# First chunk's sums of x on GpSimd, differences one a group, and attention loads in fewer issues

### What does this kernel compute?

```python
keep = is_sink | in_window                       # key < 4, or 0 <= query - key < 128
a = np.exp(scores - np.max(scores, axis=-1, keepdims=True))
a = a / (np.sum(a, axis=-1, keepdims=True) + 1e-09)
attn_out = np.matmul(a, v)
x = np.ascontiguousarray(attn_out.transpose(0, 2, 1, 3)).reshape(B * S, H * D)
# first network
h = x @ w_in
x = (h * np.clip(h + 3.0, 0.0, 6.0) / 6.0) @ w_out
# second network
h = x @ w_in
out = (h * (1.0 / (1.0 + np.exp(-1.702 * h)))) @ w_out
```

### What was edited?

The seven sums of x for the first chunk go from VectorE's program to GpSimd's, at the same turns, behind GpSimd's work on weights. VectorE's twelve differences, of which eight stood two to a turn, get a turn each. Keys and queries of a unit are loaded in 2 issues and not 4, the values in 4 and not 7, and the first two pairs' down weights are loaded behind all attention loads. Before the second pair of blocks TensorE makes 1 warming matmul and not 3.

```diff
-    RAW_PARTS = [(i * QK // 4, (i + 1) * QK // 4) for i in range(4)]
-    RAW_LANDED, V_LANDED = 16 * len(RAW_PARTS), 16 * 7
+    RAW_PARTS = [(0, QK // 2), (QK // 2, QK)]
+    RAW_LANDED, V_LANDED = 16 * len(RAW_PARTS), 16 * 4
...
-                for lo in range(0, NB, NB // 2):
-                    part = slice(lo, lo + NB // 2)
-                    sp.dma_start(values[n % 2][:, part, :], blocks[:, part, :]).then_inc(v_loaded[n % 2], 16)
+                sp.dma_start(values[n % 2][:, :, :], blocks).then_inc(v_loaded[n % 2], 16)
...
-                for lo in range(0, 2 * NB, NB // 2):
-                    part = slice(lo, lo + NB // 2)
+                for lo in (0, NB):
+                    part = slice(lo, lo + NB)
...
-                elif n in (4, 5):
-                    load_down(0, n - 4)
                 load_values(n)
+            for p in range(2):
+                load_down(0, p)
...
         @block.gpsimd
...
+            def sum_first_x(*turns):
+                for turn in turns:
+                    into, lo, hi = FIRST_SUMS[turn]
+                    first_x_valid(pool, hi - 1)
...
+                    pool.tensor_tensor(x_sums[:, into, at, :], a, b, ALU.subtract).then_inc(first_x_summed, 1)
+
+            def sums_and_weights(it, s):
+                first_weights(it, s)
+                if (it, s) in SUM_TURNS:
+                    sum_first_x(*SUM_TURNS[it, s])
+
+            SUM_TURNS = {(1, 5): (0,), (1, 11): (1,), (2, 1): (2,), (2, 3): (3,), (2, 7): (4,), (2, 9): (5,), (2, 11): (6,)}
...
-            unrolled([once_a_group(D_LAG, widen)], first_weights)
+            unrolled([once_a_group(D_LAG, widen)], sums_and_weights)
...
         @block.vector
...
-                    dve.tensor_tensor(x_sums[:, into, at, :], a, b, ALU.subtract).then_inc(first_x_summed, 1)
...
-                if (it, s) in SUM_TURNS:
-                    sum_first_x(*SUM_TURNS[it, s])
...
-            SUM_TURNS = {(1, 5): (0,), (1, 11): (1,), (2, 1): (2,), (2, 3): (3,), (2, 7): (4,), (2, 9): (5,), (2, 11): (6,)}
-            LOW_TURNS = {(1, 9): (0,), (2, 5): (1,), (3, 1): (2, 3), (3, 3): (4, 5), (3, 5): (6, 7), (3, 7): (8,),
-                         (3, 9): (9, 10), (3, 11): (11,)}
+            LOW_TURNS = {(1, 9): (0,), (1, 11): (1,), (2, 3): (2,), (2, 5): (3,), (2, 7): (4,), (2, 9): (5,), (2, 11): (6,),
+                         (3, 1): (7,), (3, 3): (8,), (3, 5): (9,), (3, 7): (10,), (3, 9): (11,)}
...
         @block.tensor
...
-                        keep_warm((6, 3, 0)[i // 2])
+                        keep_warm((6, 1, 0)[i // 2])
```

More of the change, by code:

```diff
@@ L549, in up_high_sums @@
                 pool.tensor_copy(up_split[:, n % 2, 0, 2:6, :], up_sums[:, :, :]).then_inc(up_rounded, 1)
+            def sum_first_x(*turns):
+                for turn in turns:
+                    into, lo, hi = FIRST_SUMS[turn]
+                    first_x_valid(pool, hi - 1)
+                    late = x_all[:, lo:hi, HALF_CHUNK:CHUNK]
+                    early = x_all[:, lo:hi, 0:HALF_CHUNK]
+                    at = slice(lo % 2, lo % 2 + hi - lo)
+                    if into == 0:
+                        a, b = late, x_sums[:, 1, at, :]
+                        pool.wait_ge(first_x_summed, 1)
+                    elif into == 1:
+                        a, b = late, early
+                    elif into == 2:
+                        a, b = late, x_all[:, lo - 2:hi - 2, HALF_CHUNK:CHUNK]
+                    else:
+                        a, b = early, x_sums[:, 0, at, :]
+                        pool.wait_ge(first_x_summed, turn)
+                    pool.tensor_tensor(x_sums[:, into, at, :], a, b, ALU.subtract).then_inc(first_x_summed, 1)
[4 more added lines that the diff above has]
+            SUM_TURNS = {(1, 5): (0,), (1, 11): (1,), (2, 1): (2,), (2, 3): (3,), (2, 7): (4,), (2, 9): (5,), (2, 11): (6,)}
             def first_weights(it, s):
```

### What did one profiled run look like?

The page is one execution under the profiler, slowest core; times in us unless marked ns, Lnnn a source line. Parts: engine busy times, 40 slices in busy tenths (PEclk is TensorE's granted clock), DMA queues, the critical chain, the costliest instruction groups (busy, mean ns, idle before and its releaser), DMA issues.

```text
span 594.2 us, 12672 instructions
## 1 busy us (share of the span) xinstructions
PE 586.7 (99%) x4825; PEld 528.2 (89%) x4825; DVE 406.3 (68%) x816; ACT 271.0 (46%) x599; POOL 163.4 (28%) x167
## 2 busy tenths in 40 slices
PE   9999999999999999999999999999999999999997
PEld 7888889989899898998989899898998989899896
DVE  7799977689985556764565986899655566645543
ACT  6789865646552323433134664465322134322322
POOL 1235335789600000000003788892000000000000
PEclk9999999999999999999999999999999999999999
DMA  8777672767964635445351587688548354465601
GB/s 230 224 196 207 183 299 80 306 235 272 407 243 138 230 128 192 180 146 225 124 216 66 197 297 285 215 323 316 191 140 302 126 211 162 157 214 194 233 15 71
DMA packets 23116, 121.47 MB, mean 204 GB/s; under 512 B 2816, under 2 KB 11264, under 8 KB 16928
## 3 DMA queue, kind: packets, MB, share of 16 engines
q1 hardware_dynamic: 22640, 120.52, 57.1%
q10 hardware_dynamic: 432, 0.39, 0.2%
HBM read 88.39 MB, written 32.51 MB: 203 GB/s over the span
## 4 chain that ended last, share of the span: by engine, by line
PE 88%; DVE 4%; issue 2%; ACT 2%; SPq 1%; POOL 1%; DMA 1%; DVEq 0%; ACTq 0%; POOLq 0%
PE psum L1042 12%; PE psum L1044 12%; PE psum L1043 12%; PE psum L1083 7%; PE psum L1082 7%; PE psum L1084 7%; PE psum L1077 6%; PE psum L1078 6%; PE psum L1079 6%; PE psum L963 2%; PE psum L1005 2%; PE psum L980 1%; PE psum L981 1%; DVE gated L903 1%; PE psum L990 1%
## 5 line engine op out<-in xcount | busy, mean ns | idle before, releaser
L1042 PE MATMUL psum<-x_split,up_split 128*128 128x256 f32 x672 | 190.6, 284 | 0.4 <-POOL up_split L540 0.4
L1044 PE MATMUL psum<-x_split,up_split 128*128 128x256 f32 x672 | 190.1, 283 | 0.0
L1043 PE MATMUL psum<-x_split,up_split 128*128 128x256 f32 x672 | 190.1, 283 | 0.0
L1042 PEld LDWEIGHTS psum<-x_split,up_split 128*128 128x128 f32 x672 | 128.8, 192 | 3.7 <-POOL up_split L540 1.7
L1043 PEld LDWEIGHTS psum<-x_split,up_split 128*128 128x128 f32 x672 | 128.8, 192 | 1.6
L1044 PEld LDWEIGHTS psum<-x_split,up_split 128*128 128x128 f32 x672 | 128.8, 192 | 0.0
L540 POOL TENSOR_TENSOR up_split<-up_raw,up_split 128x512 fp32r<-128x512 f32 (+1 forms) x32 | 38.2, 1211 | 185.5 <-ACT up_split L624 185.5
L885 DVE TENSOR_TENSOR hidden<-psum,hidden 128x512 f32<-128x512 f32 x48 | 32.9, 686 | 77.7 <-PE psum L1044 77.7
L683 ACT ACTIVATE gated<-hidden,one_half 128x512 f32<-128x512 f32 x48 | 32.4, 717 | 99.2 <-DVE hidden L896 99.2
L1077 PE MATMUL psum<-gated_split,down_split 128*128 128x512 f32 x192 | 75.0, 391 | 0.0
L1078 PE MATMUL psum<-gated_split,down_split 128*128 128x512 f32 x192 | 75.0, 391 | 0.0
(11 more groups left out here) (89 smaller groups left out, 1005.4 us busy)
## 6 DMA issues: line engine op xcount, KB each, us to landing
up_split<-kept_up SPq DMA_DIRECT2D x32, 1792.0 KB, 7.4
kept_up<-up_split SPq DMA_DIRECT2D x16, 1792.0 KB, 8.6
up_raw<-w SPq DMA_DIRECT2D x16, 512.0 KB, 4.6
down_raw<-w SPq DMA_DIRECT2D x16, 512.0 KB, 9.3
raw<-qk SPq DMA_DIRECT2D x28, 195.5 KB, 3.4
values<-v_keys SPq DMA_DIRECT2D x16, 192.0 KB
half_values<-v_halves SPq DMA_DIRECT2D x32, 96.0 KB
out<-y_stage SPq DMA_DIRECT2D x12, 256.0 KB, 8.6
```

The source lines that it names most:

```text
L1042: pe.matmul(product_at(q), w_high, x_high, start=d == 0, stop=False)
L1043: pe.matmul(product_at(q), w_high, x_low, start=False, stop=False)
L1044: last = pe.matmul(product_at(q), w_low, x_high, start=False, stop=d == 1)
```

### How fast was the old version?

| what | value |
| --- | --- |
| time, median of 3 (lowest, highest) | 595.17 us (594.55, 595.36) |
| the profiled execution's own time | 596.08 us |
| span of the profile | 594.2 us |
| busy: PE, PEld, DVE, ACT, POOL | 99%, 89%, 68%, 46%, 28% |
| VectorE busy of 15 us, from 30, 45 and 60 us on | 13.80, 14.89, 15.00 us |
| GpSimd busy of 15 us, from 30, 45 and 60 us on | 6.08, 8.65, 6.21 us |
| TensorE's one wait for keys and queries of attention | 0.9 us |
| granted TensorE clock in each 15 us up to 165 us | 1.00 |

### What did the forecast say?

Attention was taken as bound by TensorE at 2.77 us a group, beyond that mostly by VectorE's extra operations. Gains of 1.7 + 0.5 + 0.3 = 2.5 us took 595.2 to 592.7 us, expected range 591.0 to 595.0.

### Faster or slower?

Slower: a run takes 0.58% more time than it did.

The changed kernel takes 599.37 us (median of 5 executions, 596.58 to 599.95), the kernel before 594.97 us (594.55 to 595.36): a ratio of 1.0058, 95% interval 1.0038 to 1.0078. It is slower by 4.4 us by the medians, by about 3.5 us by the ratio, where 592.7 us and at the most 595.0 us were forecast.

What follows compares the result with a forecast made beforehand.

Steps and rivals of the forecast that it cites:

- a gain of 0.3 us: In attention's loads: fewer issues and later down weights bring unit 3's keys earlier, 0.3 us of TensorE's 0.9 us wait.
- VectorE's relief: In attention's groups: seven sums leave VectorE and differences go one a group, 1.7 us gained.
- the two warming matmuls: At attention's start: two warming matmuls fewer save 1.05 us at the most, counted as 0.5 us.
- the strongest way to a slower kernel: In attention's first groups: less warming keeps TensorE's clock low, 1 to 2 us each, about 596.7 us; chance of slower 0.07.
- The keys that TensorE waited for by 0.9 us: In attention's chain: taken as unit 3's keys, 5.69 us there; 0.3 us of the wait counted as gain.

### Why was the prediction wrong?

**The main cause.** The values of attention loaded in 4 large issues a unit, and not in 7, make TensorE run dry in the first 32 us of attention, and its clock then falls. The changed kernel took 599.37 us, 1.0058 times the kernel before; with the values alone put back into 7 issues, and all else as changed, it took 592.99 us, 0.9954 times (0.9937 to 0.9971), and the clock stayed full. That is 2.7 us faster than the kernel before, near the 2.5 us that had been forecast for the whole change. The load change by itself on the kernel before (both merges, the down weights behind them) took 601.64 us, 1.0082 times. Putting back both the values' and the keys' issues (593.30 us, 0.9948) gives no more than putting back the values'.

**The step that failed.** The prediction gave the loads a gain of 0.3 us: fewer issues, and down weights out of the way, bring the keys earlier. SyncE does issue them earlier (unit 1's from 4.2 us on and not from 6.0), but the prediction had no term for a longer time from issue to landing. In the changed kernel's profile the second half of unit 1's keys and queries, issued at 4.87 us, needed 9.72 us; before the change none of that unit's four issues needed more than 4.4 us. With the values in four issues a unit's 1.6 MB are handed over in 3.0 us, with seven in 5.0 us, while the DMA engines were at a share of 0.81 in the first 15 us already before the change. The bytes were handed over sooner and landed no sooner. The term was worth about +4.9 us (0.0082 of 596.0 us, from the run with the loads alone), not -0.3 us.

**How the lost time looks.** In the six profiles with the values in large issues TensorE stands still for 1.9 to 3.1 us, once or twice, between 10 and 32 us (a seventh, in which SyncE issued one batch at a time and was late by its own waits, is left aside), each time at or just behind a stretch in which the DMA engines are full: for unit 1's keys (2.4 us in the changed kernel), before unit 1's first product with the values (2.4 us with the loads alone changed), or in the middle of the code of the loop's first pass (2.5 us there). Between 0.2 us before the end of each stop and 1.7 us behind it the granted clock falls to 0.5, the 1.2 GHz level, for some 3 us. In the profiles a mean clock of 0.997 goes with one such stretch and 0.994 with two, so the changed kernel's median execution, at 0.994, had two where its profiled one had one. The means of the other executions agree: a full clock in no execution of the changed kernel, in one of ten with three warming matmuls, and a full one (0.999 or 1.000) in all fifteen of the two kernels that keep the rest of the change but load the values in 7 issues. A mean clock of 0.994 over 598 us is 3.6 us of full clock lost. Two stops of 2 to 2.5 us are 4 to 5 us, of which the kernel with the values in 7 issues has 1.0 us too. That makes 6.6 to 7.6 us, an estimate, where 599.37 - 592.99 = 6.4 us were measured (6.2 us by the two ratios, which allow for the two chips).

The Trainium skill says in "TensorE: Matmul & The Clock Gate", Part 1, that the array runs at 1.2 GHz when idle or cold and at 2.4 GHz when busy. The traces agree: 0.50 to 0.52 behind the stops, 1.00 elsewhere, and the one stop for keys of 1.4 us in a kernel with small issues left the clock at 1.00.

**What VectorE's relief was worth.** The prediction gave it 1.7 us, from groups that lose a sum or one of two differences. With the sums and differences alone moved the kernel took 594.11 us, 0.9974 times the kernel before (0.9950 to 0.9998), or 1.5 us less. The interval allows 0.1 to 3.0 us, and three of that kernel's ten executions lost clock. Its profile speaks for about the forecast size: from the fourth widening copy of GpSimd (one a group) to the last it takes 62.45 us and took 65.33 us, and without TensorE's stops there that no engine caused (0.4 us in it, 1.3 us before) the difference is 2.0 us, an estimate. This step was right within that, also in its reason: a group with two differences fell from 3.79 to 3.45 us, one that already ran at 2.77 us stayed there. GpSimd's work still makes VectorE slow: a difference of 256 columns took 0.41 us where GpSimd was idle and 1.32 us beside its weight work. That VectorE and GpSimd share SBUF interfaces, with contention where a VectorE instruction has two SBUF inputs, is in the Trainium skill's "GPSIMD Engine Reference", section 1, and the traces agree: GpSimd's instruction beside it took 1.28 us. With one difference a group this is met once a group. The sums of 256 columns on GpSimd took 0.73 us where no difference of VectorE ran beside them and 0.91 to 1.18 us where one did.

**What the two warming matmuls were worth.** The prediction gave them 0.5 us and named their loss, with a clock that stays low in the first groups, as the strongest way to a slower kernel. The low clock came, but not from there: with three warming matmuls and the new loads the kernel took 600.24 us (1.0064 times). Nor does the gain show by itself. The first widening copy starts at 8.46 us, 1.0 us earlier than before, but it does so too in the profile with three warming matmuls and the sums alone moved (8.46 us): the scores behind the warming matmuls begin at 6.30 us with one, where TensorE first waits 0.65 us for VectorE, and at 6.29 us with three. In the profile of the kernel before the first matmuls were slower (0.42 and not 0.27 us for 128 columns of scores, 1.65 and not 0.96 us for the three warming ones), so the 1.0 us cannot be put down to the missing warming matmuls. With the values in 7 issues and one warming matmul TensorE still waits 1.0 us for unit 1's keys. The start of attention is bound by the loads, which the prediction did not see, since in the profile before the change TensorE, slow at the start, happened to reach unit 1's keys just as they had landed: 7.56 + 4.36 = 11.92 us, and its scores began at 12.40 us.

**A smaller error.** The keys that TensorE waited for by 0.9 us before the change, in the chain from 36.64 to 42.33 us, were unit 4's and not unit 3's. The wait is gone in the changed kernel's profile, but also in that of the kernel with the sums alone moved and all loads as before, so the new loads are not needed for it; what removed it stays open.

**What stays open.** Whether the large issues do it by the shorter burst or by pieces of a row that are twice as long. With the same six issues and short pieces in five of them the kernel took 597.08 us (1.0012 times), between the changed kernel (1.0058) and the one with all old issues (0.9948). Issuing one batch at a time took 603.53 us, because the loads then came too late by themselves, and told nothing. Nor is it settled why the values do it and the keys do not: keys in 4 issues with the values in 4 took 596.57 us (1.0014 times), a part of the way back, while large issues of keys beside small ones of values cost nothing.

That the stops which the profile puts down to no load and no engine are TensorE's waits for its own code is a reading and was not tested. The trace has an instruction queue with packets of 16 KB; in three traces with such a stop in the loop's first pass (the new loads with three warming matmuls, the loads alone, the values held back until unit 1's keys had landed) a packet ended at 30.67, 31.23 and 28.11 us, and TensorE went on at 31.98, 32.45 and 29.42 us, 1.2 to 1.3 us behind it each time. The stops before unit 1's first product with the values fit as well: a packet ended at 16.18 and 16.35 us, and TensorE went on at 17.48 and 17.89 us, more than 1.1 us after the values had landed. In all, thirteen stops of 0.3 us or more between 15 and 95 us, in nine of the eleven traces, are put down to no load and no engine, and every one ended 1.2 to 1.5 us behind a packet's end.

With the values in 7 issues and the rest as changed the third packet of that queue ended at 24.47 us, and there was no stop. The first packet ended at 13.2 to 14.1 us in the four traces with the values in 7 issues, at 15.4 to 16.4 us in the five that load them in 4 at once, and at 12.6 and 12.9 us in the two that hold unit 1's values back. In the first nine that goes by the values' issues, as the times do; what holds the packets up was not tested.

The Trainium skill's "Advanced Engine Details and Errata", section "ISA Cache", gives a line of 16 KB for 256 instructions, which is the size of these packets. The Trainium skill's page "DMA: Bandwidth & Descriptors", section "Queues, rings and completion order", says that each DMA engine takes turns between queues a whole packet at a time, several descriptors each; by that, longer descriptors in the loads would hold an instruction packet up longer. The time with short pieces, 597.08 us, goes that way in part and does not prove it, and its first packet ended at 15.38 us, as late as with long ones.

### What carries over to other kernels?

Merging issues does not only save the issuing engine's time: it also hands the bytes over sooner (here 1.6 MB in 3.0 and not 5.0 us), into a line that may be full already. Where the DMA engines are at a share of 0.8 or more and TensorE lives on what lands next, look at each load's time from issue to landing before and after (here 4.4 us at most against 9.72 us), not at when it is issued. And count a stop of TensorE together with the stretch at half clock behind it: here some 3 us at half clock followed each stop of 1.9 to 3.1 us.

### What was not expected of the hardware?

Unit 1's keys and queries, the same bytes behind the same bytes, landed between 11.9 and 15.1 us after the span's start in eleven traces, and not by issue size alone: at 14.84 us in one with the old issues, at 12.26 us in one with the large ones. In the former, with the sums alone moved, TensorE stopped for 2.5 us and its clock fell as with the large issues; three of that kernel's ten executions had a clock of 0.997. One profile is one draw of this. The share of executions with a full clock (none of 5 as changed, all of 5 with the values in 7 issues) told what single profiles did not.
